# Sums of weights in two buffers, with plain tiles copied by DMA, and the x operands of the next block made within the last full group

### What is the reference?

```python
def _attn_ref(q, k, v, f_logit):            # (4, 8, 768, 48)
    f = 1.0 / (1.0 + np.exp(-f_logit))
    for t in range(S):
        state = f[:, :, t, :, None] * state + einsum('bhd,bhe->bhde', k[:, :, t], v[:, :, t])
        y[:, :, t] = einsum('bhd,bhde->bhe', q[:, :, t], state)

def _moe_ref(x, w_a, w_b, w_out):           # x 3072 x 384, inner width 1536
    return ((x @ w_a) * (x @ w_b)) @ w_out

def _moe2_ref(x, domain_probs, w1, w2):     # 4 experts, inner width 1024 each
    p = domain_probs / (domain_probs.sum(-1, keepdims=True) + 1e-09)
    for e in range(E):
        out += p[:, e:e + 1] * (np.maximum(x @ w1[e], 0.0) @ w2[e])
```

### What was edited?

- The sums of weights go into two buffers by turns (`w_s[:, q % 2]`), with room for the 11 computed sums alone. The buffers that the second network loads its sums into are a tensor of their own, `w_r`.
- The four plain tiles are no longer copied by ScalarE: `copy_w1` copies them from `w1` to `wsum` by DMA, in DRAM. A group's sums are stored in five pieces.
- The next load of `raw` is issued ahead of the store of sums, and no longer waits for ScalarE. The pace goes from 7 to 8 slots a group, and the start 8 slots earlier.
- `x2_rest` of the last six x operands is VectorE's, the other eleven stay with GpSimd. Each product waits for its own operand in the first block too.
- At a change of block, operands 0 to 6 are made between the splits of weights of the last full group, 7 to 13 within the last group, 14 to 16 at its end (ScalarE) and in the next group (VectorE).
- In the first block, eight operands instead of nine are made early, at a spacing of 8 slots instead of 5.

```diff
-    SUMS_AT, SUMS_PACE = CMIN_AT + 12, 7
+    SUMS_AT, SUMS_PACE = CMIN_AT + 4, 8
     def x2_at(n):
-        return SUMS_AT + 2 + 5 * n if n < 9 else 3 * FT1 * (NB1 - 1) + 2 + 2 * (n - 9)
+        return SUMS_AT + 4 + 8 * n if n < 8 else 3 * FT1 * (NB1 - 1) + 2 + 2 * (n - 8)
...
+        w_s = sb(making, "w_s", [128, 2, len(W_SUMS), 128])
...
             def load_w1(q):
...
                     eng.wait_ge(s_ws, 16 * q)
-                    eng.wait_ge(s_wc, 4 * q)
...
+            def copy_w1(q):
+                for r, (f, k) in W_TILE.items():
+                    e, f0 = divmod(f_tiles(q)[f], FT2)
+                    eng.dma_start(wsum[q, :, MADE.index(r), :],
+                                  w1[e, k * 128:(k + 1) * 128, f0 * 128:(f0 + 1) * 128]).then_inc(s_wcp, 16)
             def store_sums(q):
                 eng.wait_ge(s_ws, 16 * (q + 1))
-                eng.wait_ge(s_wc, 4 * (q + 1))
-                eng.dma_start(wsum[q], w_s[:, :, :]).then_inc(s_wst, 16)
+                done = 0
+                for a, b in W_RUNS:
+                    eng.dma_start(wsum[q, :, a:b, :], w_s[:, q % 2, done:done + b - a, :]).then_inc(s_wst[q % 2], 16)
+                    done += b - a
...
-                if j == SUMS_AT - 4:
+                if j == SUMS_AT - 3:
                     load_w1(0)
                 for q in range(NQ):
-                    if j == SUMS_AT + SUMS_PACE * (q + 1):
-                        store_sums(q)
+                    if j == SUMS_AT + SUMS_PACE * q + 6:
                         if q + 1 < NQ:
                             load_w1(q + 1)
+                        store_sums(q)
+                    if j == SUMS_AT + SUMS_PACE * q + 4:
+                        copy_w1(q)
...
-            def w_copy(q, n):
-                r, f, k = ((14, 1, 2), (12, 2, 1), (5, 2, 0), (6, 1, 0))[n]
-                eng.wait_ge(s_wr, w_loads(q))
-                eng.wait_ge(s_wst, 16 * q) if q else attention_done(eng)
-                eng.activation(w_s[:, MADE.index(r), :], w1_raw(f, k), ACT.Copy).then_inc(s_wc, 1)
...
             def w_sum(q, n):
                 if n == 0:
                     eng.wait_ge(s_wr, w_loads(q))
-                    eng.wait_ge(s_wst, 16 * q) if q else attention_done(eng)
+                    eng.wait_ge(s_wst[q % 2], W_STORED * (q // 2)) if q >= 2 else attention_done(eng)
...
# ScalarE, group g of the second network
-                if g % GP == 0 and g:
-                    for n in range(NX - 3, NX):
-                        x2_round(g // GP, n)
+                ahead = g // GP + 1 if g // GP + 1 < NP else None
                 if g % GP < NQ:
+                    change = ahead if g % GP == NQ - 1 else None
...
                     up_round(g + 1, 0)
+                    if change:
+                        x2_round(change, 0)
+                        x2_round(change, 1)
...
# VectorE, last group of a block
+                    if ahead:
+                        for n in range(NXT, NXS):
+                            x2_sum(ahead, n)
                     weigh(g - 1, 0)
+                    last_rest(g, 0)
                     weigh(g - 1, 1)
-                    last_rest(g, 0)
                     weigh(g - 1, 2)
                     last_rest(g, 1)
                     weigh(g - 1, 3)
+                    if ahead:
+                        for n in range(NXS, NXS + 3):
+                            x2_rest(ahead, n)
```

More of the change, by code:

```diff
@@ L73, in gated_attention_then_two_ffns @@
     NXS = 11
+    NXD = NX - NXS
+    W_TILE = {14: (1, 2), 12: (2, 1), 5: (2, 0), 6: (1, 0)}
+    W_SUMS = [r for r in MADE if r not in W_TILE]
+    W_RUNS = ((0, 1), (2, 8), (9, 11), (12, 13), (14, 15))
     PLAIN_X = ((0, B10, 4), (3, 13, B21))
@@ L229, in x_operand @@
             x2_lo[n] = sb(later, f"x2_lo{n}", [128, TB1], f32r)
-        w_s = sb(later, "w_s", [128, R, 128])
-        for n in range(9):
+        w_r = sb(later, "w_r", [128, R, 128])
+        x_late = [sb(later, f"x2_{half}11", [128, TB1], f32r) for half in ("hi", "lo")]
+        sb(later, "to_sums_end", [128, 2 * 11 * 128 - R * 128 - 2 * TB1])
+        for n in range(8):
             x_operand(n)
@@ L237, in gated_attention_then_two_ffns @@
             x2_t[n] = sb(later, f"x2_t{n}", [128, TB1])
-        used = 4 * (R * 128 + 18 * TB1 + 2 * TB1)
+        used = 4 * (2 * 11 * 128 + 16 * TB1 + 2 * TB1)
         assert used <= attn_bytes
         sb(later, "to_attn_end", [128, (attn_bytes - used) // 4])
-        for n in range(9, 12):
+        for n in range(8, 11):
             x_operand(n)
+        x2_hi[11], x2_lo[11] = x_late
         for n in range(2, NXT):
@@ L255, in gated_attention_then_two_ffns @@
         later.close()
+        making = ExitStack()
+        w_s = sb(making, "w_s", [128, 2, len(W_SUMS), 128])
+        making.close()
         wsum = nc.dram_tensor("weight_sums", (NQ, 128, R, 128), f32, kind="Internal").ap()
@@ L312, in gated_attention_then_two_ffns @@
         s_ws = sem("s_ws")
-        s_wc = sem("s_wc")
-        s_wst = sem("s_wst")
+        s_wcp = sem("s_wcp")
+        s_wst = [sem(f"s_wst{n}") for n in range(2)]
         s_wu = [sem(f"s_wu{n}") for n in range(3)]
@@ L323, in gated_attention_then_two_ffns @@
         s_x2lo = sem("s_x2lo")
+        s_x2d = sem("s_x2d")
         s_step = sem("s_step")
@@ L462, in w_downs, with sums_stored @@
             return sum(len(f_tiles(x % GP)) for x in range(g))
+        W_STORED = 16 * len(W_RUNS)
+        def sums_stored(eng):
+            for n in range(2):
+                eng.wait_ge(s_wst[n], W_STORED * (NQ // 2))
         def w_loads(q):
@@ L473, in x_slot, with x_made @@
             return X_FIRST.index(o)
-        def x_made(b, o):
-            return NX * b + x_order(b).index(o) + 1
+        def x_made(eng, b, o):
+            n = x_order(b).index(o)
+            eng.wait_ge(s_x2hi, NX * b + n + 1)
+            if n < NXS:
+                eng.wait_ge(s_x2lo, NXS * b + n + 1)
+            else:
+                eng.wait_ge(s_x2d, NXD * b + n - NXS + 1)
         def x_sum_buffer(b, n):
@@ L501, in x2_free @@
             if b == 0:
-                if n < 9:
+                if n < 8:
                     attention_done(eng)
+                elif n == 11:
+                    sums_stored(eng)
                 else:
@@ L527, in wu_raw @@
         def wu_raw(g, n):
-            return w_s[:, n * WP:n * WP + wu_width(g), :]
+            return w_r[:, n * WP:n * WP + wu_width(g), :]
         def wu_piece(g, n, half):
@@ L611, in load_w1 @@
                                   w1[e, :, f0:f0 + width].rearrange("(k p) f -> p k f", p=128)).then_inc(s_wr, 16)
+            def copy_w1(q):
[3 more added lines that the diff above has]
+                                  w1[e, k * 128:(k + 1) * 128, f0 * 128:(f0 + 1) * 128]).then_inc(s_wcp, 16)
             def store_sums(q):
                 eng.wait_ge(s_ws, 16 * (q + 1))
-                eng.wait_ge(s_wc, 4 * (q + 1))
-                eng.dma_start(wsum[q], w_s[:, :, :]).then_inc(s_wst, 16)
+                done = 0
+                for a, b in W_RUNS:
+                    eng.dma_start(wsum[q, :, a:b, :], w_s[:, q % 2, done:done + b - a, :]).then_inc(s_wst[q % 2], 16)
+                    done += b - a
             def load_wu(g, n):
                 if g == 0:
-                    eng.wait_ge(s_wst, 16 * NQ)
+                    sums_stored(eng)
+                    eng.wait_ge(s_wcp, 16 * 4 * NQ)
                 else:
@@ L635, in load_wd @@
                     eng.wait_ge(s_ws, 16 * NQ)
-                    eng.wait_ge(s_wc, 4 * NQ)
                 else:
@@ L916, in _ @@
                             x1_hi(n, k)
[L917 to L920, removed]
                 for n in range(NX):
@@ L943, in _ @@
                     up_round(g + 1, 1)
+                    if change:
+                        x2_round(change, 2)
+                        x2_round(change, 3)
                     copy(g, 3)
@@ L946, in _ @@
                     up_round(g + 1, 2)
+                    if change:
+                        x2_round(change, 4)
+                        x2_round(change, 5)
                     h2_round(g, 1)
@@ L956, in _ @@
                     h2_round(g, 5)
-                else:
+                    if change:
+                        x2_round(change, 6)
+                else:
+                    if ahead:
+                        for n in range(7, NXS):
+                            x2_round(ahead, n)
+                    last_round(g, 0)
                     if g + 1 < G:
                         up_round(g + 1, 0)
-                    last_round(g, 0)
+                    last_round(g, 1)
+                    if ahead:
+                        for n in range(NXS, NXS + 3):
+                            x2_round(ahead, n)
                     if g + 1 < G:
                         up_round(g + 1, 1)
-                    last_round(g, 1)
+                    down_round(g, 0)
+                    last_round(g, 2)
```

(47 more changed lines are left out.)

### What does the profiler show before the change?

One profiled execution on the slowest core, in us unless ns is written; L12 is line 12 of the kernel. 1 busy time (PEld: TensorE's weight loads), 2 busy tenths in 40 slices (PEclk: granted clock), 3 DMA queues, 4 the chain that ended last, 5 costly groups with the idle time before them and its releaser, 6 DMA issues.

```text
span 1405.9 us, 23428 instructions
## 1 busy us (share of the span) xinstructions
PE 1350.6 (96%) x8187; PEld 1315.4 (94%) x8187; DVE 838.9 (60%) x1656; ACT 609.8 (43%) x1267; POOL 597.2 (42%) x599
## 2 busy tenths in 40 slices
PE   8999999999999778999999989999899999899999
PEld 7999999999999778998999989999899999899998
DVE  8775555555532222226777657787567776567765
ACT  5544343334322222335454544445544545454442
POOL 4542212112114666323444474444754445744441
PEclk9999999999999999999999999999999999999999
DMA  7542222232102322302323234332233322343321
GB/s 168 158 111 47 60 64 52 56 64 64 35 27 70 110 90 97 112 29 90 91 90 91 69 90 124 91 91 82 76 121 94 92 91 67 90 127 94 92 66 46
DMA packets 68648, 118.78 MB, mean 84 GB/s; under 512 B 6833, under 2 KB 50353, under 8 KB 68529
## 3 DMA queue, kind: packets, MB, share of 16 engines
q1 hardware_dynamic: 68528, 117.25, 29.7%
HBM read 97.96 MB, written 14.55 MB: 80 GB/s over the span
## 4 chain that ended last, share of the span: by engine, by line
PE 85%; POOL 6%; DMA 4%; DVE 1%; issue 1%; ACT 0%; SPq 0%; ACTq 0%; DVEq 0%
PE bank L1797 10%; PE bank L1798 10%; PE bank L1799 10%; PE bank L1596 9%; PE bank L1597 8%; PE bank L1598 8%; PE bank L1691 7%; PE bank L1693 7%; PE bank L1692 7%; DMA raw<-w 4%; PE bank L1561 2%; PE bank L1591 2%; POOL x_lo L1036 1%; PE bank L1584 1%; PE bank L1570 1%
## 5 line engine op out<-in xcount | busy, mean ns | idle before, releaser
L1093 POOL TENSOR_TENSOR wu<-w_s,wu 128x640 fp32r<-128x640 f32 (+1 forms) x132 | 200.8, 1526 | 296.3 <-ACT wu L841 296.2
L1797 PE MATMUL bank<-wd,h_hi 128*128 128x384 f32 x768 | 261.0, 340 | 0.0
L1798 PE MATMUL bank<-wd,h_hi 128*128 128x384 f32 x768 | 258.7, 337 | 0.0
L1799 PE MATMUL bank<-wd,h_lo 128*128 128x384 f32 x768 | 258.3, 336 | 0.0
L1430 DVE SCALAR_TENSOR_TENSOR xt<-bank,pn,xt 128x384 f32<-128x384 f32 x288 | 177.3, 616 | 115.1 <-PE bank L1799 106.1
L1691 PE MATMUL bank<-x_hi,wu 128*128 128x384 f32 x600 | 202.9, 338 | 17.3 <-POOL x_lo L1036 14.5
L868 ACT ACTIVATE h_hi<-h 128x384 fp32r<-128x384 f32 x240 | 124.7, 524 | 195.2 <-DVE h L1381 83.1
L1596 PE MATMUL bank<-xs_hi,wab 128*128 128x384 f32 x576 | 201.7, 350 | 4.9 <-ACT a_sb L879 4.9
L1693 PE MATMUL bank<-x_lo,wu 128*128 128x384 f32 x600 | 203.5, 339 | 0.0
L1692 PE MATMUL bank<-x_hi,wu 128*128 128x384 f32 x600 | 201.7, 336 | 0.0
L1597 PE MATMUL bank<-xs_hi,wab 128*128 128x384 f32 x576 | 195.5, 339 | 0.0
(11 more groups left out here) (137 smaller groups left out, 2424.3 us busy)
## 6 DMA issues: line engine op xcount, KB each, us to landing
w_s<-weight_sums SPq DMA_DIRECT2D x120, 320.0 KB, 2.9
raw<-w SPq DMA_DIRECT2D x48, 576.0 KB, 4.0
unit<-fkq SPq DMA_DIRECT2D x62, 216.0 KB, 4.2
weight_sums<-w_s SPq DMA_DIRECT2D x10, 960.0 KB, 4.7
v_in<-v_chunks SPq DMA_DIRECT2D x32, 144.0 KB, 3.9
out<-xt SPq DMA_DIRECT2D x24, 192.0 KB, 4.4
xt<-ystage SPq DMA_DIRECT2D x48, 72.0 KB, 2.2
raw<-wa SPq DMA_DIRECT2D x6, 384.0 KB, 3.9
```

What stands on the lines that cost most here:

```text
L1093: eng.tensor_tensor(wu_piece(g, n, 1), wu_raw(g, n), wu_piece(g, n, 0).bitcast(f32), ALU.subtract).then_inc(s_ulo, 1)
L1797: eng.matmul(o, hh, w_hi, start=(f == fs[0]), stop=False)
L1798: eng.matmul(o, hh, w_lo, start=False, stop=False)
L1799: mm = eng.matmul(o, hl, w_hi, start=False, stop=(f == fs[-1]))
```

### How long did it take before?

| | |
|---|---|
| median of 3 runs | 1407.68 us (1404.76 to 1407.96) |
| the profiled execution: its own time, its span | 1407.65 us, 1405.9 us |
| TensorE busy | 1350.6 us, 96% |
| VectorE, ScalarE, GpSimd busy | 838.9, 609.8, 597.2 us |
| chain that ended last | PE 85%, POOL 6%, DMA 4%, the rest 5% or less |

### Did it help?

Change in run time: -4.1%.

| | before | after |
|---|---|---|
| median | 1407.67 us | 1348.99 us (4 runs, 1348.89 to 1350.22) |
| ratio to before, 95% interval | | 0.959 (0.9573 to 0.9606) |
| span of the profiled execution | 1405.9 us | 1347.3 us |
| TensorE busy | 1350.6 us, 96% | 1331.3 us, 99% |

The kernel is 58.7 us faster.

What follows compares the result with a forecast made beforehand. The prediction took TensorE to bound the kernel where the change acts, and subtracted 28 us for the sums and 16 us for the changes of block: 1407.7 - 28 - 16 = 1363.7 us. Predicted 1364 us, range 1351 to 1378.

Steps and rivals of the forecast that it cites:

- ring of load, sums and store: Making of the weight sums beside the first network: load, sums, store, load again, 16.1 us a round, 5.8 of it load.
- TensorE sets the time in both places: Stage of the sums and three changes of block: TensorE is the limit, losing about 38 us and about 19 us.
- ScalarE in the ring: Stage of the sums: ScalarE's tile copies wait 62 us for loads, so h splits late, TensorE's 21.8 us on h_lo.
- A round would take 13.8 us: Stage of the sums after the change: load of 4 us plus 9.8 us of GpSimd, against a planned 12.6 us.
- Ten rounds: End of the sums: rounds end late, VectorE's last sums of x wait for GpSimd, stalling h's split about 9 us.
- the forecast path: End of the sums: late GpSimd delays VectorE's last sums of x, which stall the split of h about 9 us.
- The changes of block give 16 us of 19: Three changes of block: about 19 us lost, 3 us left for new ScalarE and VectorE waits, net gain 16 us.
- The small DMA copies and five-piece stores: Strongest opposing case, in the sums: rounds exceed 16 us, stage-end stalls of 50 us, kernel about 1413 us; slower 0.03.
- The stall of 9 us: End of the sums: h's split stalls about 9 us because VectorE's last sums of x wait for GpSimd.

### Why the kernel is 59 us faster, and why 44 were forecast

The main cause: while the first network ran, TensorE was held back by a ring of load, sums and store that took 15.4 us a round and whose second round began late, and now it is not: 913 matmuls in 160 us where there were 697. The new order of the making of the sums brought 38.4 us, measured with the work at the changes of block put back (1368.45 us against 1406.8); the x operands made inside the last full group brought the other 19.5 us (1368.45 to 1348.99). Together that is 57.8 us and not 58.7, as the kernel before took 1406.8 us beside this experiment and 1407.67 us beside the kernel after.

- *TensorE sets the time in both places, and loses about 38 us in the one and 19 us in the other.* Right. Both sums came from matmuls missing against the full rate (697 where 915 would fit into 160 us, and 35 too few at a change of block), and 37.8 us (by the matmuls counted) and 19.5 us (by the measured times) came back. Idle time alone, 26.8 and 14.5 us, would have been too little: with the clock at 0.93 and 0.88 in these stretches, the matmuls between the waits were slow too. With the waits gone the mean granted clock is 1.00. The Trainium skill, "Perfetto Trace Analysis", in "Matmul Optimizations", says that the engine scales its power with its use, so that matmuls should run back to back. The traces agree; by them the slower clock is somewhat over a quarter of what came back in each place (37.8 - 26.8 and 19.5 - 14.5 us).
- *ScalarE in the ring is TensorE's wait for `h_lo`.* Right as a path: with ScalarE's copies replaced by DMA copies (and the store in five pieces for it) in the kernel before, that wait fell from 21.8 to 3.7 us. But it was not the thing to remove: a round still took 15.4 us and the kernel 1389.4 us, so that 17 us came back and 21 stayed lost, most of it as one wait of TensorE, 13.7 us, for the last `xs_lo`, which stands in GpSimd's program behind sums that are late. With ScalarE put back into the new ring it waited 34 us for loads, and the kernel took 1354.1 us, 5 us more. What matters is the pace of the ring against the slots (9 matmuls each, about 1.57 us, by which every engine's program is put in order); ScalarE was one of the ways on which its lag was handed on.
- *A round would take 13.8 us, 4 us of load and 9.8 us of GpSimd.* Nearly: 13.2 us from the second round on, 13.3 us over all, with loads of 4.2 us. The 16.1 us a round before was the gap of one pair of loads; from the second round on the mean was 15.4 us.
- *Ten rounds, each 1.2 us longer than the 12.6 us of its slots, end late; VectorE's last sums of x wait for GpSimd and TensorE loses 9 us.* This is the step that failed, and most of the miss. The mechanism is there, but with nothing lost. GpSimd's `x_lo` (the rest of an x operand) behind the last sum ends at 541.9 us, and VectorE starts the sum of x that waits for it at 544.85 us: 2.9 us to spare, and TensorE does not wait here at all.

  The backlog had been worked out as ten times a difference of two nearly equal numbers. That difference was 13.3 - 12.6 = 0.7 us instead of 1.2, and it counts nine times from the first round's start to the last's: some 6 us behind the slots, not 12 (5.8 by the trace: 533.4 us against 527.6 for the slot). And the end of the stage holds more than was allowed for, 8.7 us and not the 3 that 12 us of lag and 9 us of stall leave: from the slot of the last round's first sum to VectorE's use of the `x_lo` there are 11 slots, 17.2 us, of which GpSimd needs 8.5 (533.4 to 541.9 us). 17.2 - 8.5 - 5.8 leaves the 2.9 us.

  The other side of the margin was tried. With 2.2 us more in each round (stores issued ahead of the load) the forecast path did stall: VectorE waited 7.3 us for that `x_lo` and TensorE 5.1 us behind it, besides 6.7 us for an `xs_lo`, and the kernel took 1364.6 us. With the sums and the first x operands started 8 slots later GpSimd's last round began 13.7 us later, and the kernel took 1359.4 us, 10.5 us more. There only 1.5 us of TensorE's wait came by the forecast path, and 7.0 us by one that the prediction did not have: an x operand lies in the memory of the sums' buffers, and ScalarE waited 10.1 us for the last sums to be stored before it could write it. In the kernel after this path too has room: the stores have landed by 544.7 us, when SyncE, which waits for them as well, issues its next load, and ScalarE writes its first plain x operand, the one that lies there, at 547.9 us.
- *The changes of block give 16 us of 19, the rest goes to new waits on ScalarE and VectorE.* Mis-sized by those 3 us: 19.5 us came back. Of such waits at the first change one can be seen, ScalarE waiting for VectorE's sum of x at 765 us, 2.5 us, and TensorE does not feel it: 232 matmuls in the 40 us around it.
- *The small DMA copies and five-piece stores could make rounds longer than 16 us.* They did not. They do cost issue time, 2.3 us for five stores, and it is hidden only since the next load is issued ahead of them: with the stores first the kernel took 15.6 us more.

Taken together: 28 forecast and 38 measured for the sums, 16 and 19.5 for the changes of block. The stall of 9 us that did not come is most of the difference; the forecast's own terms, 38 less 9, make 29 and not 28.

The two lines of after that show the margin, GpSimd's `x_lo` behind the last sum:

```profile
540.88 1.03 POOL L1078 TENSOR_TENSOR x_lo<-x_t,x_hi 128x384 fp32r<-128x384 f32 x1
```

and VectorE's sum of x that waits for it:

```profile
544.85 0.55 DVE L1331 TENSOR_TENSOR x_t<-xt 128x384 f32<-128x384 f32 x1
```

What is open: how the 38 us divide among the parts of the new ring. The traces give the last round's start 34.1 us earlier. Of that, 16.7 us are there at the second round's start (444.7 and 428.0 us), for the most part because the first x operand among GpSimd's sums comes earlier: with it and the sums 8 slots later, the second round began 12.5 us later. The other 17.4 us are shorter rounds, 13.2 us for 15.4, and with the stores ahead of the load again a round took 15.5 us in spite of the second buffer. The parts undone one at a time cost 15.6 us (order of load and store), 10.5 us (8 slots later) and 5.1 us (ScalarE in the ring); they work through the same margin and need not add up. The second buffer was not taken back by itself, so what it brings is not shown.

### What carries over to other kernels?

When a side chain runs beside the bottleneck, compare its time per round, times the rounds, with the time that the bottleneck gives it, and its start; to take one engine out of the chain moves the wait to the next place where the lag is felt. A buffer laid over the chain's memory is such a place too. Size a loss by the work that is missing against the full rate, not by idle time alone. A forecast stall that is many times the difference of two close numbers should go into the range, not into the middle.

### What was not expected of the hardware?

- An operation of an in-order engine that waits for a later slot of another engine held the whole ring: 13.65 us of GpSimd's time in the first round before, for an x operand placed among the sums.
- The load of 576 KB took 5.8 us right behind the issue of one store of 960 KB, but 4.0 us behind five stores of 704 KB together, which SyncE took 2.3 us to issue; the largest of them, 384 KB, lands 2.4 us after its own issue (median). With these stores the cost was in SyncE's issuing, and the load behind them landed no later than the 4.2 us it takes ahead of them.
